# Chunk outputs and state updates on half of TensorE's columns, and expert weights loaded from another queue

**Profiler page.** One profiled execution on the slowest core, in us unless ns is written; L12 is line 12 of the kernel. 1 busy time (PEld: TensorE's weight loads), 2 busy tenths in 40 slices (PEclk: granted clock), 3 DMA queues, 4 the chain that ended last, 5 costly groups with the idle time before them and its releaser, 6 DMA issues.

```text
span 969.1 us, 18697 instructions
## 1 busy us (share of the span) xinstructions
PE 927.2 (96%) x6410; PEld 912.1 (94%) x6411; DVE 441.2 (46%) x992; ACT 255.8 (26%) x462; POOL 406.1 (42%) x407
## 2 busy tenths in 40 slices
PE   4899999999999999999889989999999999999997
PEld 4799999999999999999879989999999999999996
DVE  6555164635637464545542534353333435262322
ACT  1142221311222122323421431232313224141211
POOL 4334333524434262624533344253443443534343
PEclk9899999999999999999999989999999999999999
DMA  7457212212121221004251412415151525312122
GB/s 175 115 180 238 65 35 59 56 43 59 49 58 41 61 54 32 25 1 127 48 170 56 140 58 70 163 51 176 41 194 49 181 75 175 89 47 71 41 75 67
DMA packets 94959, 85.02 MB, mean 88 GB/s; under 512 B 51994, under 2 KB 84450, under 8 KB 94912
## 3 DMA queue, kind: packets, MB, share of 16 engines
q1 hardware_dynamic: 72816, 53.94, 19.4%
q0 software_dynamic: 12096, 25.69, 8.7%
q10 hardware_dynamic: 10000, 4.82, 1.7%
HBM read 69.55 MB, written 21.15 MB: 94 GB/s over the span
## 4 chain that ended last, share of the span: by engine, by line
PE 44%; DMA 4%; issue 2%; DVE 1%; POOL 1%; POOLq 0%; DVEq 0%; ACT 0%; ACTq 0%; SPq 0%
PE ps L1298 14%; PE ps L1299 14%; PE ps L1300 14%; PE ps L1337 2%; DMA xg<-x_rows,ent_e 1%; DMA prev<-out,ent 1%; DMA ent<-lists 1%; DMA out<-yrow,ent 1%; DMA e_raw<-ew 0%; POOL lists L492 0%; DMA xg<-x_rows,ent 0%; DVE w1l L923 0%; POOL prev L594 0%; POOLq L87 0%; DVE yrow L1015 0%
## 5 line engine op out<-in xcount | busy, mean ns | idle before, releaser
L1298 PE MATMUL ps<-xgh,w1h 128*128 128x256 f32 (+1 forms) x648 | 182.7, 282 | 1.7 <-DVE xgl L989 1.0
L1300 PE MATMUL ps<-xgh,w1l 128*128 128x256 f32 (+1 forms) x648 | 182.8, 282 | 0.0
L1299 PE MATMUL ps<-xgl,w1h 128*128 128x256 f32 (+1 forms) x648 | 182.8, 282 | 0.0
L1298 PE MATMUL ps<-yh,wh 128*128 128x384 f32 x432 | 148.5, 344 | 5.0 <-ACT hmax L1102 2.1
L1192 ACT ACTIVATE gh<-ps 128x512 fp32r<-128x512 f32 x108 | 64.0, 597 | 323.8 <-PE ps L1300 280.2
L1299 PE MATMUL ps<-yl,wh 128*128 128x384 f32 x432 | 145.3, 336 | 1.2 <-issue 1.2
L1300 PE MATMUL ps<-yh,wl 128*128 128x384 f32 x432 | 145.4, 337 | 0.5 <-issue 0.4
L1298 PE MATMUL ps<-w2h,gh 128*128 128x384 f32 x408 | 140.2, 344 | 0.4 <-DVE gl L994 0.4
L594 POOL DMA_INDIRECT prev<-out,ent x50 | 59.7, 1194 | 188.6 <-DMA ent<-lists 180.9
L1299 PE MATMUL ps<-w2l,gh 128*128 128x384 f32 x408 | 137.6, 337 | 0.0
L1300 PE MATMUL ps<-w2h,gl 128*128 128x384 f32 x408 | 137.5, 337 | 0.0
(11 more groups left out here) (171 smaller groups left out, 1619.8 us busy)
## 6 DMA issues: line engine op xcount, KB each, us to landing
ew_raw<-ew SPq DMA_DIRECT2D x28, 768.0 KB
v_sb<-vN SPq DMA_DIRECT2D x24, 192.0 KB, 2.6
wraw<-moe_w SPq DMA_DIRECT2D x8, 576.0 KB, 5.1
out<-zrow SPq DMA_DIRECT2D x1, 4608.0 KB, 17.4
x_rows<-x_sb ACTq DMA_DIRECT2D x8, 576.0 KB
kn_sb<-kN SPq DMA_DIRECT2D x20, 192.0 KB, 2.7
k_raw<-kT SPq DMA_DIRECT2D x48, 72.0 KB, 1.9
r_raw<-rT SPq DMA_DIRECT2D x48, 72.0 KB, 2.0
```

Source lines behind the costliest of these rows:

```text
L1298: pe.matmul(o, ah, bh, start=start, stop=False)
L1299: pe.matmul(o, ah, bl, start=False, stop=False)
L1300: return pe.matmul(o, al, bh, start=False, stop=stop)
```

**Starting point.**

| what | before |
|---|---|
| time, median of 3 | 971.85 us |
| the profiled execution | 971.5 us, span 969.1 us |
| PE (TensorE matmul) busy | 927.2 us, 96% of the span |
| PEld (TensorE weight load) busy | 912.1 us, 94% |
| DVE (VectorE) busy | 441.2 us, 46% |
| ACT (ScalarE) busy | 255.8 us, 26% |
| POOL (GpSimd) busy | 406.1 us, 42% |
| mean granted TensorE clock | 0.986 of full speed |
| DMA | 85.02 MB, mean 88 GB/s |

**Computes.**

```python
# B, H, S, D = 4, 8, 768, 48
for t in range(S):
    cur = einsum('bhd,bhe->bhde', u * kt, vt)
    y[:, :, t] = einsum('bhd,bhde->bhe', rt, state + cur)
    state = w * state + einsum('bhd,bhe->bhde', kt, vt)
x = y as (3072, 384)
h = maximum(maximum(x @ w1, x @ w2), x @ w3)        # 384 -> 768
x = h @ w_out                                       # 768 -> 384
noisy = x @ w_gate + log1p(exp(x @ w_noise)) * noise
top2 = the two best of 8 experts; top2_w = softmax over the two
out[token] = sum over its two e of top2_w * (relu(x @ w1[e]) @ w2[e])   # 384 -> 1024 -> 384
```

**Patch.**

`outputs` splits each product over the tokens: the stationary operand is 64 tokens instead of 128, and the two halves write partitions 0 to 63 and 64 to 127 of the same bank. The update of the state moves from `products` to the front of `outputs` and goes by head: 48 columns of keys against that head's 48 columns of values, instead of 128 columns (two heads with padding) against 96. VectorE takes up the new state one step later. The raw expert weights are loaded by ScalarE's queue after the last tile of the expert two before, all four pieces together, where SyncE's queue loaded them piece by piece as the buffer came free; SyncE keeps the loads of the lists' entries. The first load waits for the gather of the third tile. The first early tile waits for `x_ok` bank by bank.

```diff
 products(b, cc):
-                if cc < 5:
-                    pe.wait_ge(kupd_ok, updates(b, cc + 1))
-                    ...
-                    for p in range(PAIRS):
-                        mm = pe.matmul(upd[:, p, :], k_upd[:, p, :, :].rearrange("j h d -> j (h d)"), v_sb[:, c, p, :], start=True, stop=True)
-                    mm.then_inc(u_mm, 1)
 outputs(b, cc):
+                if not known(updates(b, cc), 1):
+                    pe.wait_ge(state_ok, updates(b, cc))
+                if cc < 5:
+                    pe.wait_ge(kupd_ok, updates(b, cc + 1))
+                    for p in range(PAIRS):
+                        for h in range(2):
+                            dims = slice(h * HD, (h + 1) * HD)
+                            mm = pe.matmul(upd[h * HB:h * HB + HD, p, dims], k_upd[:, p, h, :], v_sb[:, c, p, dims], start=True, stop=True)
+                    mm.then_inc(u_mm, 1)
...
                 for p in range(PAIRS):
                     at = p * PD
                     if cc:
-                        pe.matmul(ps[6][:, at:at + PD], q_hat[cc % 2][:, p, :], state[cc % 2][:, p, :], start=True, stop=False, ...)
+                        for toks in HALF:
+                            pe.matmul(ps[6][toks, at:at + PD], q_hat[cc % 2][:, p, toks], state[cc % 2][:, p, :], start=True, stop=False, ...)
                     for h in range(2):
-                        mm = pe.matmul(ps[6][:, at + h * HD:at + (h + 1) * HD], scores[:, p, h, :], v_sb[:, c, p, h * HD:(h + 1) * HD], ...)
+                        for toks in HALF:
+                            mm = pe.matmul(ps[6][toks, at + h * HD:at + (h + 1) * HD], scores[:, p, h, toks],
+                                           v_sb[:, c, p, h * HD:(h + 1) * HD], ...)
 VectorE's period (the same for chunks at + 1, at + 2 and in the prologue):
                     masks(b, at)
-                    states(b, at)
                     own_weights(b, at)
...
                 hidden_max(i, 2)
                 if attends:
+                    states(b, at)
                     rows_of_y(b, at)
 SyncE, before:
-                load_first(first, m0)
-                load_expert(e + 1)        # each piece waits for ewh_ok, ewl_ok of expert e
-                load_others(first, n, m0)
+                load_entries(first, n, m0)
 ScalarE, at the end of expert(e):
+                if load_next:
+                    act.wait_ge(ewl_ok, NPE * (e + 2))
+                    load_expert(e + 2)
 ScalarE, before turn_rows(2):
+            act.wait_ge(xg_in, 16 * TS * (EARLY + 1))
+            load_expert(1)
 TensorE, early(g):
-                if g == 0:
-                    pe.wait_ge(x_ok, BS * NBLK)
                 for f in range(F2T):
+                    if g == 0 and f < 2 * BS and f % 2 == 0:
+                        pe.wait_ge(x_ok, BS * (NBLK - 1) + f // 2 + 1)
                     first_product(g, 0, f, T)
```

More of the change, by code:

```diff
@@ L127, in build @@
         rku = sb("rku", [P, PAIRS, CH], where=turn1)
-        k_upd = sb("k_upd", [P, PAIRS, 2, HB], where=turn1)
+        k_upd = sb("k_upd", [P, PAIRS, 2, HD], where=turn1)
         scores = sb("scores", [P, PAIRS, 2, CH], where=turn1)
@@ L362, in _, with load_entries @@
                 sp.dma_start(e0_raw[q % 2][:, :], src[0, :, at:at + PIECE]).then_inc(e0_in[q % 2], 16)
[L364 to L385, removed]
+            def load_entries(first, n, m0):
+                with sp.Fori(0, n) as t:
+                    sp.wait_ge(xg_in, 32 * (m0 + t + EARLY))
+                    sp.dma_start(ent[:, :, :], lists[bass.ds(first + t * T, T), :].rearrange("(s p) w -> p s w", p=P)
+                                 ).then_inc(entG_in, 16)
             def expert_plan(e):
@@ L390, in expert_plan @@
                         sp.value_load(plan[0:1, 4, bass.ds(e, 1)], min_val=0, max_val=(NE - 1) * NTOK))
-            sp.wait_ge(x_mm, BS * NBLK)
-            load_expert(1)
             sp.wait_ge(plan_ok, 1)
-            n, m0, first = expert_plan(0)
             sp.wait_ge(x_stored, 16 * NBLK)
             sp.wait_ge(listed, 16 * 2 * BS * (NBLK + 1))
-            load_first(first, m0)
-            load_others(first, n, m0)
-            with sp.Fori(1, NE - 1) as e:
+            with sp.Fori(0, NE - 1) as e:
                 n, m0, first = expert_plan(e)
-                load_first(first, m0)
-                load_expert(e + 1)
-                load_others(first, n, m0)
+                load_entries(first, n, m0)
             n, m0, first = expert_plan(NE - 1)
-            load_first(first, m0)
-            load_others(first, n, m0)
+            load_entries(first, n, m0)
             for more in range(2):
@@ L431, in _ @@
                                    base=0, pattern=[[1, P]], channel_multiplier=-1))
-            own(pool.memset(k_upd[:, :, :, :], 0.0))
             for s in range(2):
@@ L462, in new_state @@
                     pool.wait_ge(u_mm, updates(b, cc))
-                pool.tensor_tensor(k_upd[:, :, :, 0:HD], kn_sb[:, c, :, :].rearrange("j q (h d) -> j q h d", h=2), wu_nat[:, :, :, :],
+                pool.tensor_tensor(k_upd[:, :, :, :], kn_sb[:, c, :, :].rearrange("j q (h d) -> j q h d", h=2), wu_nat[:, :, :, :],
                                    ALU.mult).then_inc(kupd_ok, 1)
@@ L686, in states @@
                     dve.wait_ge(faded_ok, 4 * b + cc)
-                for h, rows in enumerate(HALF):
-                    cols = slice(h * HD, (h + 1) * HD)
+                for h in range(2):
+                    rows, cols = slice(h * HB, h * HB + HD), slice(h * HD, (h + 1) * HD)
                     if cc:
@@ L880, in period @@
                     masks(b, at + 1)
-                    states(b, at + 1)
                     own_weights(b, at + 1)
@@ L889, in period @@
                 if attends:
+                    states(b, at + 1)
                     rows_of_y(b, at + 1)
@@ L903, in period @@
                     masks(b, at + 2)
-                    states(b, at + 2)
                     own_weights(b, at + 2)
@@ L910, in period @@
                     split_y_low(b, at + 1, 4)
+                    states(b, at + 2)
                     rows_of_y(b, at + 2)
@@ L930, in _ @@
             masks(0, 0)
-            states(0, 0)
             own_weights(0, 0)
             queries(0, 1)
+            states(0, 0)
             rows_of_y(0, 0)
             masks(0, 1)
-            states(0, 1)
             own_weights(0, 1)
@@ L939, in _ @@
             queries(0, 2)
+            states(0, 1)
             rows_of_y(0, 1)
             masks(0, 2)
-            states(0, 2)
             own_weights(0, 2)
@@ L945, in _ @@
             split_piece_low(0)
+            states(0, 2)
             rows_of_y(0, 2)
@@ L1192, in high_rows, with load_expert @@
                 act.activation(gh[:, 2 * q:2 * q + 2, :], ps[q][:, :].rearrange("p (f t) -> p f t", f=2), ACT.Relu).then_inc(gh_ok, 1)
+            def load_expert(e):
+                for q in range(NPE):
+                    src, at = (ew1, q * PIECE) if q * PIECE < W1P else (ew2, q * PIECE - W1P)
+                    act.dma_start(ew_raw[:, q * PIECE:(q + 1) * PIECE],
+                                  src[bass.ds(e, 1), :, at:at + PIECE].rearrange("a p n -> (a p) n")).then_inc(ew_in, 16)
             def tile(m, e, t, first, par, split_next):
@@ L1204, in tile, with expert @@
                     split_high(1 - par, 0, NPE, ew_raw, 0)
-            def expert(e, par, split_next):
+            def expert(e, par, split_next, load_next):
                 n = act.value_load(plan[0:1, 0, bass.ds(e, 1)], min_val=1, max_val=NTOK // T)
@@ L1228, in _ @@
                 for par in range(2):
-                    expert(2 * m + par, par, True)
-            expert(NE - 2, 0, True)
-            expert(NE - 1, 1, False)
+                    expert(2 * m + par, par, True, True)
+            expert(NE - 2, 0, True, False)
+            expert(NE - 1, 1, False, False)
         @block.tensor
@@ L1260, in products @@
                 mm.then_inc(own_mm, 1)
-                if cc < 5:
-                    pe.wait_ge(kupd_ok, updates(b, cc + 1))
-                    pe.wait_ge(v_in[c], 16 * (2 * b + cc // BS + 1))
-                    if not known(updates(b, cc), 1):
-                        pe.wait_ge(state_ok, updates(b, cc))
-                    for p in range(PAIRS):
-                        mm = pe.matmul(upd[:, p, :], k_upd[:, p, :, :].rearrange("j h d -> j (h d)"), v_sb[:, c, p, :], start=True, stop=True)
-                    mm.then_inc(u_mm, 1)
             def outputs(b, cc):
@@ L1272, in outputs @@
                 pe.wait_ge(v_in[c], 16 * (2 * b + cc // BS + 1))
+                if not known(updates(b, cc), 1):
[3 more added lines that the diff above has]
+                    for p in range(PAIRS):
+                        for h in range(2):
+                            dims = slice(h * HD, (h + 1) * HD)
```

(17 more changed lines are left out.)

**After the run.** The edit saved 3.5% of the run time.

The kernel after took 935.38 us (median of 4, 933.35 to 936.45) against 969.95 us before in the same series: a ratio of 0.9652, interval 0.9623 to 0.9682, so 34.6 us less. The forecast was 955 us with 936 to 971: the direction was right, the gain of 17 us was half of what came, and the time lies just under the range.

What follows compares the result with a forecast made beforehand. The prediction took TensorE's own sequence and real waits to bound the kernel. From 971.9 us it took 19 for outputs and update, added 4 for mode changes, took 2 for loads: about 955 us, range 936 to 971.

Steps and rivals of the forecast that it cites:

- TensorE bounds the kernel: Both halves of the kernel: matmul records cover 96% of the span, so only TensorE's own sequence and its real waits count.
- The price of a record in halves: Outputs and update: if loads of half the weight columns also overlap, 0.034 to 0.055 us a record, likely 0.042.
- The outputs' records: One chunk's outputs, over 24 chunks: 2.68 us fall to about 2.0, 16 us off in all.
- Changes of shape: Entering and leaving the halved mode may cost 0.1 us twice in each output, 3 to 5 us in all.
- The update: The state update by head, over 20 updates: 0.81 us falls to 0.67, 3 us off in all.
- The loads: Expert loads moved: 4.0 and 3.3 us were lost once each to gathers; the move may return 2 or 3.
- The place of the update: The later update and VectorE's state addition sit beside 4.7 us of hidden products and should stay hidden.
- a late load: ScalarE waiting for a late expert load after a half tile may take as much as moving the loads returns.
- The other side: Half-width records keep 0.068 us as a floor: outputs 3.3 us, updates 1.1, kernel near 990 us; chance of slower 0.14.

**Why the prediction was right in direction and half in size.**

The main cause of the outcome is overlap in TensorE. Small float32 products with 48 or 96 moving columns that alternate between the two halves of the array's columns run two at a time. The stretch for one chunk's outputs fell from 2.68 to 1.69 us up to the next product, 1.60 of it for its 48 records, and that for the update from 0.81 to 0.40. With the same records in an order where neighbours use the same half, the kernel took 963.8 us, by its ratio 27 us more, and a record cost twice as much.

- **TensorE bounds the kernel, so its own sequence counts.** Right. It was busy for 96% of the span before and after, and with the outputs in halves alone the kernel went from 967.7 to 948.8 us.
- **The price of a record in halves: the step that failed.** The prediction saw that 48 and 96 moving columns cost about the same (0.10 to 0.11 us) and took that for the price of loading 128 columns of weights. This reading stands: with 64 columns of weights and no partner in the other half, a record with 48 moving columns costs 0.053 us and one with 96 costs 0.095. Then it halved the price of the scores' records, which alternate between halves of the rows (0.068 us), for half the weights, and put a margin on it: 0.034 to 0.055 us, 0.042 likely, for all records alike. The runs showed a price by moving columns once two halves overlap: 0.068 us for 128 columns, 0.045 for 96, 0.025 to 0.0275 for 48, about 0.5 ns a column. It is not one by weights: with 64 columns of weights in both, 96 moving columns cost 0.045 us and 48 cost 0.0275. The rule can be read, in hindsight, from the scores' stretch of before: 0.068 / 128 = 0.53 ns, times 4 x 96 + 8 x 48 columns, is 0.41 us a pair of heads and 1.63 a chunk (measured 1.60), and for the update 16 x 48 columns give 0.41 us (measured 0.40). On average a record cost 0.033 us in the outputs and 0.025 in the update, below the lowest price that was allowed for. Even 0.034 for all would have made the sum 943 us.
- **The sum, term by term.** These are estimates at the loop's prices. The outputs' records were put at 16 us less; they gave some 23 (2.60 to 1.60 us on 20 chunks, 1.70 to 0.94 on the four without a state). Changes of shape were put at 4 us of cost, without a row to show it; 0.10 us to enter halves and 0.09 to leave are 4.6 on 24 chunks, so this term was right. The update was put at 3; from 0.81 to 0.40 us on 20 chunks is 8.2, and the transposes that stood in front of it fell from 0.49 to 0.41, 1.6 more. The loads were put at 2; alone they gave 5.2. 23 - 4.6 + 8.2 + 1.6 + 5.2 = 33.4 us, against 34.6 measured. Of the 17.6 us that came beyond the forecast, the price of the records is some 12. That the sum fits so well is in part luck: the prologue's three chunks have prices and waits of their own, and the dense layer starts 7 us earlier in the trace.
- **The place of the update was taken for neutral.** The prediction saw the later update only as hidden work for VectorE. For TensorE the place decides. With the update by head in its old place, and nothing else changed, the kernel gained nothing (971.2 against 967.7 us, ratio 1.0023), and with it put back there in the kernel after it cost 14 us: it needs changes of shape of its own, and in each pass of the loop the run of small records from the scores through the transposes into the update ends in pauses of 0.3 to 1.1 us without a releaser, in some passes with the granted clock at 0.50 for 3.4 us behind them. In front of the outputs the same update was worth 8.5 us over its old shape. Why TensorE pauses stays open.
- **Loads.** Predicted was a gain from gathers that no longer collide with weights, eaten up by a late load. The late load didn't show: among ScalarE's waits there is none for the weights whose loads moved. The gain was larger: with the loads alone moved the kernel went from 967.7 to 962.4 us. To hold back the first load alone took away a wait of 3.3 us and gained nothing (967.7 against 968.0 us); with all loads moved the 4.0 us wait near 570 us and the half clock behind it went. That this was the gain fits the traces and was not tested by itself.
- **The other side.** A floor of 0.068 us a record would have given 990 us. There is none: with the outputs in quarters of 32 tokens records came every 0.014 us, at 934.9 us for the kernel.

**What to carry to other kernels.**

When small products leave part of the array idle, let neighbours in the instruction stream use different parts of it. With two halves of the columns they could then be priced by their moving columns, and from a row that already alternates (here 1.09 us for 16 records of 128 columns) the price per column could be read off; with four parts of rows and columns that price did not hold. Put all work of one shape together, since each change costs 0.1 us, and look at the stretch around it for pauses without a releaser before adding many small records to an already dense one. Take a part's worth from its run beside the others, not only alone: the update was worth nothing alone and 8.5 us in its new place.

**What the runs showed of the hardware.**

- Halves of the columns overlap fully: 0.09 us for a state record beside one of the same half, 0.045 when halves alternate. The Trainium skill, TensorEngine Tiling (Array Packing), Key Properties, says that different tiles can load weights and multiply in parallel; the trace agrees, and adds that the order of the records must alternate.
- A change of shape costs 0.10 us: transposes then outputs 0.65 us from start to start with whole columns, 0.75 with halves; transposes then update 0.49 and 0.59. The Trainium skill, TensorEngine Tiling (Array Packing), Key Properties, says that a change of tiling mode drains TensorE; the 0.10 us fit that, though the trace shows only the later start.
- Records of 48 and 96 columns came every 0.014 us in quarters. The Trainium skill, TensorE: Matmul & The Clock Gate, Back-to-back issue gap, gives about 25 ns as the least for up to 64 columns; here the measurement decides, and it is lower when four parts alternate.
- In the scores, four parts of rows and columns took 1.03 us for 32 records of 128 moving columns, 0.25 ns a column, where two row halves took 1.09 for 16 records, 0.53 ns a column. But moving 64 columns in place of 128 in half of the 32 records gave only 0.01 us. What binds there stays open.
- The pauses without a releaser come at the same place in each pass of a loop, within a few records, and more often where many small records stand close: 3.5 us in all inside the update by head at its old place, 4.1 us at the scores on four parts and the transposes behind them, none in the scores or transposes of the kernel after. Instructions that arrive late from memory don't explain them: with the update by head at its old place, queue q8, whose packets grow with TensorE's records, moved none between 205 and 440 us, and the pauses at 286 to 288, 346 to 348 and 400 us lie in that stretch; the kernel after moved 18 packets on it between 205 and 410 us and has no pause of this kind there. What stops TensorE stays open.
- Behind a pause the granted clock fell to 0.50 (1.2 GHz) for 3.4 and 6.8 us in some cases (after 1.13 us of standing still within a stretch of short records, and with the 4.0 us of waiting for rows), and not in others (two waits of 1.2 us in the kernel after).
